# Gate values loaded earlier and opened one chunk ahead instead of two, and a sixth row tile taken last

### What is the reference?

```python
# attention: per head, over t
m_new = maximum(f_gate + m, i_gate); f = exp(f_gate + m - m_new); i = exp(i_gate - m_new)
C = f * C + i * outer(v_t, k_t);  n = f * n + i * k_t
y[t] = sigmoid(o_gate_t) * (C @ q_t) / maximum(abs(n @ q_t), 1.0)
# token and channel MLP
u = x + (relu(x.T @ w_tok1) @ w_tok2).T          # 768 -> 256 -> 768
x = u + relu(u @ w_ch1) @ w_ch2                  # 320 -> 1536 -> 320
# gated MLP
h = gelu(x @ w_in); u, v = split(h)              # 320 -> 512 + 512
v_n = (v - mean(v)) / sqrt(var(v) + 1e-6) * g_ln
v_s = einsum('ts,bsd->btd', w_sg, v_n) + b_sg    # the token sums
out = x + (u * v_s) @ w_out                      # 512 -> 320
```

### What was edited?

In the loop of loads the gate values of chunk c come ahead of its turned keys and queries. ScalarE opens gate c+1 in chunk c where it opened c+2, and the opening of gate 1 ahead of the loop is gone. In the gated MLP's first batch the three transposes are parted: two after the first tile, the third after the second, in TensorE, ScalarE and DVE alike. The first two token sums of each batch are made over five row tiles each, and then each gets its sixth.

```diff
@@ sync: loads of chunk c
             load_rows(c)
+            sp.wait_ge(opened, c - 1)
+            load_gate(c)
             sp.wait_ge(sc_ready, c - 1)
             sp.wait_ge(carrier_ready, c - 1)
             load_turned(c)
-            sp.wait_ge(opened, c - 1)
-            load_gate(c)
@@ scalar
         carrier(0)
-        open_gate(1)
         for c in range(NC):
...
-            if c + 2 < NC:
-                open_gate(c + 2)
+            if c + 1 < NC:
+                open_gate(c + 1)
@@ scalar (and vector alike)
-                if b == 0 and q == 1:
-                    turned(NCK - 1, 0, x2h, slice((NCK - 1) * CK, NCK * CK))
+                if b == 0 and q < 2:
+                    turned(NCK - 1, 0, x2h, slice((NCK - 1) * CK, NCK * CK), ((0, 1), (2,))[q])
@@ tensor
-        def mixed(b, q):
+        def mixed(b, q, rows_of_v=range(NC)):
...
-            pe.wait_ge(wide_taken, gate_bank_free(w))
-            for s in range(NC):
+            if rows_of_v[0] == 0:
+                pe.wait_ge(wide_taken, gate_bank_free(w))
+            for s in rows_of_v:
...
-            ins.then_inc(wide_ready, 1)
+            if s == NC - 1:
+                ins.then_inc(wide_ready, 1)
...
+                if b == 0 and q == 0:
+                    pe.wait_ge(tokb_taken, tokb_n(NCK - 1, TPC - 1) + 4)
+                    turn(NCK - 1, 0, x2c, (0, 1))
                 if b == 0 and q == 1:
-                    pe.wait_ge(tokb_taken, tokb_n(NCK - 1, TPC - 1) + 4)
-                    turn(NCK - 1, 0, x2c)
+                    turn(NCK - 1, 0, x2c, (2,))
...
-            for q in range(NS):
+            for rows_of_v in (range(NC - 1), range(NC - 1, NC)):
+                for q in range(2):
+                    mixed(b, q, rows_of_v)
+            for q in range(2, NS):
                 mixed(b, q)
```

More of the change, by code:

```diff
@@ L1133, in _ @@
                     results(b - 1, 1)
-                if b == 0 and q == 1:
-                    turned(NCK - 1, 0, NF, x2h, x2l, slice((NCK - 1) * CK, NCK * CK))
+                if b == 0 and q < 2:
+                    turned(NCK - 1, 0, NF, x2h, x2l, slice((NCK - 1) * CK, NCK * CK), ((0, 1), (2,))[q])
             for q in range(NS):
```

### What did one profiled run look like?

One profiled execution on the slowest core, in us unless ns is written; L12 is line 12 of the kernel. 1 busy time (PEld: TensorE's weight loads), 2 busy tenths in 40 slices (PEclk: granted clock), 3 DMA queues, 4 the chain that ended last, 5 costly groups with the idle time before them and its releaser, 6 DMA issues.

```text
span 354.9 us, 8187 instructions
## 1 busy us (share of the span) xinstructions
PE 332.5 (94%) x3384; PEld 318.6 (90%) x3384; DVE 174.1 (49%) x355; ACT 138.2 (39%) x252; POOL 142.8 (40%) x172
## 2 busy tenths in 40 slices
PE   3798788699999999999999999989989999999996
PEld 2687677699999999999999999978889998899996
DVE  8686756555533334233422432049973247953332
ACT  8335455835442123213311334138941027941110
POOL 7545586949680041005000105614863133832330
PEclk9965568899999999999999999999999999999999
DMA  6869759420432002000200000400000100010002
GB/s 172 254 190 322 205 140 200 137 81 2 148 121 59 2 0 89 0 0 0 89 0 0 0 2 4 160 0 1 2 0 2 56 0 3 0 56 2 0 20 92
DMA packets 11547, 23.16 MB, mean 65 GB/s; under 512 B 1184, under 2 KB 7072, under 8 KB 11520
## 3 DMA queue, kind: packets, MB, share of 16 engines
q1 hardware_dynamic: 11520, 22.78, 22.3%
HBM read 20.81 MB, written 1.97 MB: 64 GB/s over the span
## 4 chain that ended last, share of the span: by engine, by line
PE 72%; ACT 6%; issue 2%; DVE 2%; POOL 2%; POOLq 0%; ACTq 0%
PE expo L1149 15%; PE score L1149 11%; PE head L1149 6%; PE head L1400 4%; PE head L1398 4%; PE head L1399 4%; PE gain L1149 2%; PE gain L1353 2%; PE expo L1450 2%; PE expo L1449 2%; PE expo L1448 2%; PE score L1400 2%; PE score L1398 2%; PE score L1399 2%; PE gain L1448 2%
## 5 line engine op out<-in xcount | busy, mean ns | idle before, releaser
L629 POOL COPY X<-x2c 128x960 f32<-128x960 f32 x4 | 4.0, 988 | 82.3 <-DVE x2c L1062 82.3
L804 ACT ACTIVATE hidh<-expo 128x384 fp32r<-128x384 f32 x32 | 15.7, 492 | 45.0 <-PE expo L1149 45.0
L1149 PE MATMUL expo<-uh,ch1h 128*128 128x384 f32 x96 | 32.7, 340 | 0.0
L1149 PE MATMUL expo<-ul,ch1h 128*128 128x384 f32 x96 | 32.1, 335 | 0.0
L1032 DVE SCALAR_TENSOR_TENSOR hidl<-expo,hidh 128x384 fp32r<-128x384 f32 x32 | 17.8, 558 | 26.5 <-ACT hidh L804 26.5
L1398 PE MATMUL head<-ch2h,hidh 128*128 128x320 f32 x96 | 30.2, 314 | 0.0
L1400 PE MATMUL head<-ch2h,hidl 128*128 128x320 f32 x96 | 29.7, 309 | 0.0
L1399 PE MATMUL head<-ch2l,hidh 128*128 128x320 f32 x96 | 29.6, 309 | 0.0
L656 POOL TENSOR_TENSOR gtl<-tmp,gth 128x384 fp32r<-128x384 f32 x14 | 14.6, 1042 | 30.5 <-ACT gth L871 30.5
L871 ACT ACTIVATE gth<-tmp 128x384 fp32r<-128x384 f32 x14 | 7.3, 525 | 39.1 <-DVE tmp L1112 39.1
L1149 PE MATMUL expo<-uh,ch1l 128*128 128x384 f32 x64 | 21.4, 334 | 0.0
(11 more groups left out here) (309 smaller groups left out, 1062.0 us busy)
## 6 DMA issues: line engine op xcount, KB each, us to landing
stage<-w_sgT_dram SPq DMA_DIRECT2D x3, 768.0 KB, 4.5
kr<-kn_dram SPq DMA_DIRECT2D x6, 320.0 KB, 4.7
vr<-vn_dram SPq DMA_DIRECT2D x6, 320.0 KB, 6.7
kt<-kT_dram SPq DMA_DIRECT2D x12, 160.0 KB
qt<-qT_dram SPq DMA_DIRECT2D x12, 160.0 KB
X<-on_dram SPq DMA_DIRECT2D x6, 320.0 KB, 7.3
stage<-w_ch_dram SPq DMA_DIRECT2D x3, 640.0 KB, 4.3
out_dram<-yo SPq DMA_DIRECT2D x12, 160.0 KB, 1.8
```

Of the source, the lines that this page charges most:

```text
L804: act.activation(hidh[:, f, :], WIDE[wide_n(0, f) % 3][:, 0:CK], ACT.Relu).then_inc(hi_ready, 1)
L1149: ins = pe.matmul(bank, a, x, start=(n == 0), stop=(n == len(terms) - 1))
```

### What were the times without the change?

| | |
|---|---|
| time, median of 3 runs (lowest, highest) | 353.87 us (351.95, 356.74) |
| the profiled execution's own time, its span | 356.76 us, 354.9 us |
| TensorE matmul busy | 332.5 us (94%) |
| DVE / ScalarE / GpSimd busy | 174.1 / 138.2 / 142.8 us |
| share of TensorE in the chain that ended last | 72% |
| TensorE waiting in all for the state (`St`), once | 3.2 us |
| ScalarE waiting for gate values from the DMA, twice | 3.5 us |

### What did the forecast say?

TensorE was taken to set the end, 332.5 of 354.9 us busy. Terms 2.4 + 0.7 + 1.2 = 4.3 us, from 353.9 to about 349.8 us with a little taken off for varying transfer lateness; range 346.8 to 353.0.

### Faster or slower?

Change in run time: -1.4%.

| | before | after |
|---|---|---|
| time, median of 10 runs each | 355.13 us | 349.13 us (347.60 to 350.88) |
| ratio, 95% interval | | 0.9856 (0.9817 to 0.9895) |
| span of the profiled execution | 354.9 us | 345.8 us |

The ratio leaves executions in a slower state out, so it is nearer to 1 than the two medians are; of 355.13 us it is 5.1 us (3.7 to 6.5). The two profiled executions lie 9.1 us apart, more than the kernels do, so the pair has to be taken apart before it is believed.

The account below looks back on a forecast made before the run.

Parts of the forecast that it names:

- Gates: Chunk 4: gates opened one chunk ahead spare ScalarE's 3.15 us wait, so TensorE's carries start 2.4 us sooner.
- Third transpose: Gated MLP's first batch: put one tile later, it finds its bank free; 0.7 us counted of 0.98 waited.
- Sixth row tile: Token sums: fifteen matmuls of the next sum, 2.6 us, cover the tile's 1.17 us lateness; 1.2 us gained.
- The way to the other side: Chunk 5: keys and queries landing 6 us later start scores at 66, kernel ends near 356; chance of slower 0.03.

### Why was the prediction right?

Forecast were 349.8 us, from 346.8 to 353.0, within 2%; measured were 349.13 us, ratio 0.9856 (0.9817 to 0.9895), which is 5.1 us where the three terms summed to 4.3.

**The main cause.** Two waits of TensorE, the engine that sets the end, were closed in the gated MLP, and that is shown: from the carries of the last chunk (TensorE's products with the state) to the last matmul, six kernels without that part of the change took 280.49 to 280.55 us, the two with it 277.92 and 277.94, so 2.6 us; timed alone the part gave 2.3 us (0.7 to 3.8). Loading the gate values earlier and opening them one chunk ahead, timed alone, gave 2.0 us (0.4 to 3.6), and which waits in the chunks these came from stays open. Together that is 4.6 us; the whole change measured 5.1 (3.7 to 6.5).

**Gates.** The prediction read a chain from one trace: ScalarE stands 3.15 us for a gate, and behind it the token copies, GpSimd's difference and decay, DVE's state and TensorE's carries; opening one chunk ahead removes 2.4 us of it. The chain is shown. With the last gate's transfer made late, ScalarE stood 9.59 us and the step from chunk 3's carries to chunk 4's grew from about 6.6 us to 15.82; with the same transfer opened one chunk ahead it was 6.58. The step in the profiled pair fits too (9.00 to 6.63, 2.37 us). That trace held even more: after the stall TensorE ran at a lower granted clock, and the step to chunk 5's carries was 6.43 us against 5.52, another 0.91 that the sum left out.

What the prediction took only lightly is that the size belongs to the run. With the transposes and sums changed and the gate code as before, another execution had a wait of 0.61 us and a step of 6.86, hence only some 0.3 us to gain. And three kernels whose traces show no stall there, with steps of 6.58 or 6.59, were not clearly faster than the kernel before: the load order alone (ratio 1.0011, 0.9962 to 1.0059), the later opening alone (0.9988, 0.9939 to 1.0038), and the later opening with the late transfer (1.0053, 1.0011 to 1.0095). A stall of 3 us can hardly be the usual one, so the mis-sized term is 2.4 us. That the timed 2.0 us comes near it is in part luck: its interval holds a quarter of it too, and it may come from ahead of chunk 3.

**Third transpose.** Put one tile later than the other two, it was to find its bank free; that was counted at 0.7 us, of 0.98 waited, because ScalarE might give some back. Nothing was given back: TensorE's stretch from the first tile of the gated MLP to the first token sum fell from 25.35 to 24.23 us, 1.12.

**Sixth row tile.** With the next sum's first rows ahead of it, its wait was to be covered. Counted at 1.2 us for a wait of 1.17, it gave 1.47 (10.94 to 9.47 us from the first sum to the fourth). The row of the wait understates it, since a matmul's modelled end runs past the start of the next: the starts stood 1.50 us apart, at 258.55 and 260.05, where 0.17 is the step, and the first matmul after the wait was slower too (0.29 us to the next start). The same order in the second batch gained nothing: from the first batch's fourth sum to the last matmul it is 84.88 us before and 84.86 after.

**The way to the other side.** Queries that land 6 us later, now that they queue behind the gate, were feared. In the trace after, scores of chunk 5 did wait 1.10 us for them, but in that time the state was not ready either, and the step from chunk 3's carries to chunk 4's was 6.63 us, as in kernels where no such wait is seen (6.58 and 6.59).

**The rest of the pair.** 3.25 us of the 9.1 between the two profiled executions lie ahead of chunk 3's carries. There TensorE stops in the middle of runs of matmuls, with no engine and no transfer named, for 3.46 us in all before and 1.90 after, which is 1.56 of the 3.25; the rest was not taken apart. The rows before, then after:

```profile
35.80 1.74 PE L1218 MATMUL gain<-St,qc 64*64 64x41 f32 x57 [1.32 <-issue]
...
41.24 1.92 PE L1209 MATMUL gain<-v,ks 64*64 64x41 f32 x58 [1.06 <-issue]
...
50.64 0.44 PE L1226 MATMUL head<-v,Pr 64*64 64x41 f32 x15 [1.08 <-issue]
```

```profile
29.23 1.29 PE L1208 MATMUL gain<-v,ks 64*64 64x41 f32 x36 [1.14 <-issue]
...
34.93 1.74 PE L1217 MATMUL gain<-St,qc 64*64 64x41 f32 x57 [0.49 <-issue]
...
47.77 0.44 PE L1225 MATMUL head<-v,Pr 64*64 64x41 f32 x15 [0.27 <-issue]
```

The stops come at the same four places of TensorE's program, 125, 127 and 253 matmuls apart. In the other kernels these had gaps from none to 2.42 us, and with the load order alone, which timed like the kernel before, three of them had 2.24, 2.42 and 1.97. That they come and go is shown; what they are, and whether the change has a share in them, is not. How much of the 2.0 us timed for loading and opening the gates otherwise is a difference in such stops cannot be told either.

### What carries over to other kernels?

In an in-order queue, put a wait for a transfer behind the work that other engines need, not ahead of it: the same late transfer made the kernel 10.9 us slower in one place of ScalarE's queue and 1.9 us in the other, where TensorE's wait was 0.91 us instead of 10.15. On the engine that sets the end, fill a wait with work that is due anyway, such as the next sum's first rows. And take the size of a DMA wait from several executions: one trace tells the chain, not the usual length (3.15 and 0.61 us in two executions with the same gate code).

### What did the runs show of the hardware?

An idle TensorE cost more than the idle time. After the 3.18 us stall of the kernel before, its stretch from 64.87 ran at a mean granted clock of 0.61, against 1.00 in the stretch from 71.30; from 65.79 to 69.30 it was 0.51, the lower level (columns: busy us and instruction counts of PE, PEld, DVE, ACT and POOL, then clock, DMA share, GB/s):

```profile
64.87:69.30 4.43, 4.43 (x160) 4.42 (x160) 3.12 (x7) 4.08 (x5) 4.43 (x5) 0.61 0.26 61
71.30:75.00 3.70, 3.70 (x140) 3.65 (x140) 2.14 (x5) 2.22 (x2) 1.67 (x2) 1.00 0.55 187
```

Chunk 4's products took 1.99 us there and 1.15 after the change, and the step from chunk 4's carries to chunk 5's was 6.43 us against 5.52; in the five other kernels without a long stall it was 5.36 or 5.37. After the 10.15 us stall of the late gate the clock was at the lower level, 0.50 (1.2 of 2.4 GHz), for the next 3.35 us. The Trainium skill (TensorE: Matmul & The Clock Gate, Part 1) says that the clock gate goes by how busy TensorE has been lately; these rows agree.

A transfer of 320 KB landed later with more queued ahead of it. The last gate, issued at 53.50 behind about 1.5 MB of channel weights, was waited for until 66.59, 13.1 us; the gate loads of the kernel after landed 4.3 to 9.7 us after their issue, 5.6 at the median. The Trainium skill (DMA: Bandwidth & Descriptors, Queues, rings and completion order) says that each DMA engine takes the descriptors of a ring in order; the 13.1 us fit that.
